# Levels ahead in two engines' orders, the first chunk's block results added by TensorE, and near copies shared between VectorE and ScalarE

**Trace summary.** How to read it: one execution, slowest core, us unless ns; L and a number is a source line. 1 busy time by engine, 2 the same in 40 slices (tenths; PEclk the granted TensorE clock), 3 DMA queues, 4 the chain that set the end, 5 groups by cost and what they waited for, 6 DMA issues and landing times.

```text
span 1050.3 us, 25193 instructions
## 1 busy us (share of the span) xinstructions
PE 1022.1 (97%) x10320; PEld 887.4 (84%) x10320; DVE 643.4 (61%) x1697; ACT 504.9 (48%) x1134; POOL 24.5 (2%) x48
## 2 busy tenths in 40 slices
PE   6989999999999999999999999999999999999998
PEld 6777788788788878888888888899998989999898
DVE  7998987888788878878866444343423424234332
ACT  6877765655555565556655434242322323233232
POOL 2011110000000000000000000000000000000000
PEclk9999999999999999999999999999999999999999
DMA  6641102111221212112100700001001010010000
GB/s 185 195 138 39 39 17 69 39 44 47 59 54 46 55 56 54 40 40 70 40 17 22 262 19 34 28 1 61 1 1 61 1 61 1 1 60 0 30 0 30
DMA packets 65695, 52.89 MB, mean 50 GB/s; under 512 B 29232, under 2 KB 58032, under 8 KB 65584
## 3 DMA queue, kind: packets, MB, share of 16 engines
q1 hardware_dynamic: 65152, 51.04, 16.5%
q10 hardware_dynamic: 432, 0.30, 0.1%
HBM read 41.88 MB, written 9.44 MB: 49 GB/s over the span
## 4 chain that ended last, share of the span: by engine, by line
PE 88%; DVE 5%; ACT 5%; issue 2%; POOL 0%; DVEq 0%; ACTq 0%; POOLq 0%
PE psum L828 25%; PE psum L830 25%; PE psum L829 25%; PE psum L659 3%; ACT rz L1016 2%; PE psum L651 2%; PE psum L732 2%; PE psum L737 1%; PE psum L766 1%; PE psum L721 1%; DVE rd L1362 1%; PE psum L803 1%; PE psum L807 1%; PE psum L696 0%; DVE a_blk L1329 0%
## 5 line engine op out<-in xcount | busy, mean ns | idle before, releaser
L991 ACT CAST g_hi<-g_full 128x512 fp32r<-128x512 f32 x120 | 74.5, 621 | 326.5 <-PE psum L830 194.0
L1519 DVE TENSOR_TENSOR g_lo<-g_full,g_hi 128x512 fp32r<-128x512 f32 x120 | 82.5, 688 | 209.3 <-ACT g_hi L991 209.3
L828 PE MATMUL psum<-x_hi,w_hi 128*128 128x512 f32 x432 | 172.0, 398 | 0.8 <-issue 0.8
L830 PE MATMUL psum<-x_hi,w_lo 128*128 128x512 f32 x432 | 168.5, 390 | 0.0
L829 PE MATMUL psum<-x_lo,w_hi 128*128 128x512 f32 x432 | 168.2, 389 | 0.0
L1016 ACT ACTIVATE rz<-rd,head_mask 96x256 f32<-96x256 f32 x220 | 99.6, 501 | 19.8 <-DVE rd L1362 19.7
L830 PEld LDWEIGHTS psum<-x_hi,w_lo 128*128 128x128 f32 x432 | 81.1, 188 | 17.5
L829 PEld LDWEIGHTS psum<-x_lo,w_hi 128*128 128x128 f32 x432 | 81.3, 188 | 16.4 <-issue 0.8
L828 PEld LDWEIGHTS psum<-x_hi,w_hi 128*128 128x128 f32 x432 | 81.2, 188 | 16.2 <-DVE state L1433 0.8
L828 PE MATMUL psum<-g_hi,w_hi 128*128 128x512 f32 x216 | 84.5, 391 | 0.0
L830 PE MATMUL psum<-g_hi,w_lo 128*128 128x512 f32 x216 | 84.1, 389 | 0.0
(11 more groups left out here) (150 smaller groups left out, 2112.8 us busy)
## 6 DMA issues: line engine op xcount, KB each, us to landing
w_raw<-in_moe_w_out SPq DMA_DIRECT2D x7, 768.0 KB, 6.2
vt<-in_v SPq DMA_DIRECT2D x48, 96.0 KB, 2.5
vn<-in_v SPq DMA_DIRECT2D x48, 96.0 KB, 2.6
x_scratch<-x_out SPq DMA_DIRECT2D x18, 256.0 KB, 2.3
x_in<-x_scratch SPq DMA_DIRECT2D x6, 768.0 KB, 4.8
out_y<-o_sb SPq DMA_DIRECT2D x5, 768.0 KB, 4.0
rt<-in_r SPq DMA_DIRECT2D x39, 96.0 KB
kt<-in_k SPq DMA_DIRECT2D x39, 96.0 KB
```

Of the source, the lines that this page charges most:

```text
L828: mm(o, a_hi, b_hi, start=first, stop=False, skip_group_check=True)
L830: return mm(o, a_lo, b_hi, start=False, stop=last, skip_group_check=True)
L991: return nc.scalar.copy(hi, src).then_inc(ready, 1)
L1519: return tt(lo, src, hi.bitcast(F32), SUB).then_inc(ready, 1)
```

**Starting point.**

| | before |
|---|---|
| median of 3 runs | 1054.08 us (1053.47 to 1054.89) |
| profiled execution | 1052.26 us, span 1050.3 us |
| TensorE matmul busy | 1022.1 us (97%) |
| VectorE busy | 643.4 us (61%) |
| ScalarE busy | 504.9 us (48%) |
| chain that ended last | PE 88%, DVE 5%, ACT 5%, issue 2% |
| granted TensorE clock | 1.00 in all stages |

**Task.**

```python
for t in range(S):                      # per batch b and head h, state is D x D
    cur = einsum('bhd,bhe->bhde', u * k[t], v[t])
    y[t] = einsum('bhd,bhde->bhe', r[t], state + cur)
    state = w[t][..., None] * state + einsum('bhd,bhe->bhde', k[t], v[t])
x = y.transpose(0, 2, 1, 3).reshape(3072, 384)
x = (sigmoid(x @ w_gate) * (x @ w_val)) @ w_out     # d_ff 1536
out = relu(x @ w_in) ** 2 @ w_out2                  # d_ff 2048
```

**Modification.** In the first chunk the products of values and weights that were added into `y_blk` by VectorE stay in a buffer of their own, and TensorE adds them in PSUM as it transposes. Level steps come earlier in the orders of VectorE and ScalarE. The copy of a finished tile out of PSUM moves from a chunk's end into the next chunk's second slot. The copies of level 4 into `att` (`h = 16`) move from VectorE to ScalarE. Weight pieces are loaded later. The first activation of ScalarE is a Sigmoid and no longer a copy. Two of the first chunk's splits of x move ahead of pair steps.

```diff
+        vtmp_early = Region(common.at).put("vtmp_early", [P, 6, DM])
-        PAIR_STEPS = ("rk0", "rk1", "rk0 u", "rk2", "rk3", "sums")
+        PAIR_STEPS = ("rk0", "rk1", "rk2", "rk3", "rk0 u", "sums")
 # hi_in_chunk: one split a slot
-            i = first + THIRDS + slot - FIRST_SPLIT_SLOT - 1
+            i = first + THIRDS + slot - FIRST_SPLIT_SLOT - 2
 # result_in_blocks; tmp is vtmp_early in the first chunk, part 1 isn't called there
+                tt(tmp[:, :, 5:6, :], vt[:, :, 0:1, :], weight(9, 10), ALU.mult
+                   ).then_inc(ysm.sem, 4 if in_first_chunk(n) else 1)
 # SyncE, early_window and chunk 1
-                for i in range(PARTS + 2 * n, min(PARTS + 2 * n + 2, NP1)):
-                    load_weights(i)
+                if n > 0:
+                    load_weights(PARTS + n - 1)
+            window(1, 0)
+            load_weights(2 * PARTS)
+            load_weights(2 * PARTS + 1)
+            window(1, 1)
+            load_weights(2 * PARTS + 2)
 # TensorE, transpose_x
+                if isinstance(c, int) and c == 0:
+                    for a, j in enumerate((1, 2, 3, 2, 3, 3)):
+                        nc.tensor.matmul(psum[:, bank, j * P:(j + 1) * P], vtmp_early[:, a, i * P:(i + 1) * P],
+                                         ident[:, :], is_transpose=True, start=False, stop=False,
+                                         skip_group_check=True)
 # TensorE, down
+                if f == 0:
+                    at_least(pe, x2_ready, m * KC)
 # ScalarE, attention
                     take_kg(n, FAR)
+                    set_aside(n, 2)
                 elif slot == 1:
-                    set_aside(n, 2)
+                    set_aside(n, 3)
                 elif slot == 2:
-                    set_aside(n, 3)
+                    set_aside(n, 4)
                 elif slot == 3:
-                    set_aside(n, 4)
                     set_aside(n, 5)
...
                 elif slot == 7:
                     take_keys(n)
+                    take_blocks_of_16(n)
 # ScalarE, first_slots
                 take_kg(c * G, FAR)
+                set_aside(c * G, 3)
                 feed(m, 0, 1)
-                set_aside(c * G, 3)
+                set_aside(c * G, 4)
+                if m > 0:
+                    store_tile(m - 1)
                 feed(m, 0, 2)
-                set_aside(c * G, 4)
+                set_aside(c * G, 5)
                 feed(m, 1, 1)
-                set_aside(c * G, 5)
                 set_aside(c * G, 6)
 # ScalarE, end of chunk; and ahead of first_chunk
-                store_tile(m)
-            copy(rz[2][:, 0, 0, 0:HALF], att[0:HD, 0, 0, 0:HALF])
+            nc.scalar.activation(rz[2][:, 0, 0, 0:HALF], att[0:HD, 0, 0, 0:HALF], ACT.Sigmoid)
 # VectorE, near_weights: no wait for far_ready, levels 2 and 3 in turns by rows; the h = 16 copies are gone
 # VectorE, attention
-                if slot == 0:
+                if slot == 0 and g == 0:
+                    ahead("rk0", "rw")
+                    next_level(n, 2)
+                    ahead("rk1", "ww", "rk0 u", "rk2")
+                    next_level(n, 3)
+                    ahead("rww", "kw", "rk3")
+                    next_level(n, 4)
+                elif slot == 0:
                     ahead("rk0", "rw", "rk1", "ww", "rk0 u", "rk2", "rww", "kw")
-                elif slot == 1:
-                    if g == 0:
-                        next_level(n, 2)
-                        next_level(n, 3)
-                    else:
-                        ahead("rk3", "sums")
+                elif slot == 1 and g > 0:
+                    next_level(n, 2)
+                    ahead("rk3")
+                elif slot == 2 and g == 0:
+                    feed_lo(m, FPU * g)
+                    ahead("sums")
+                    next_level(n, 5)
+                    ahead(*F_STEPS)
                 elif slot == 2:
...
+                    next_level(n, 3)
                     feed_lo(m, FPU * g)
+                    ahead("sums")
+                elif slot == 3 and g == 0:
                     ahead(*G_STEPS)
                 elif slot == 3:
                     next_level(n, 4)
+                    ahead(*F_STEPS)
                     next_level(n, 5)
+                    ahead(*G_STEPS)
                 elif slot == 4:
+                    if not (last and g == G - 1):
+                        dve.wait_ge(blk.sem, blk_after(n + 1, "sums"))
 # VectorE, first_chunk
                     result_in_blocks(dve, tt, n, 0, n, 0)
-                    result_in_blocks(dve, tt, n, 0, n, 1)
                     near_weights_early(n)
+                    if n == G - 1:
+                        split_x(0, 0)
+                        split_x(0, 1)
                     ahead(*PAIR_STEPS[len(first):])
...
-                split_tile(0)
+                split_x(0, 2)
```

More of the change, by code:

```diff
@@ L409, in hi_in_chunk @@
                 return range(first, first + THIRDS)
-            i = first + THIRDS + slot - FIRST_SPLIT_SLOT - 1
-            return range(i, i + 1) if slot > FIRST_SPLIT_SLOT and i < FIRST_SPLITS else range(0)
+            i = first + THIRDS + slot - FIRST_SPLIT_SLOT - 2
+            return range(i, i + 1) if slot > FIRST_SPLIT_SLOT + 1 and i < FIRST_SPLITS else range(0)
         X3_SPLIT_AT = 6
@@ L427, in result_in_blocks @@
             y = y_blk[:, :, g * HD:(g + 1) * HD].rearrange("p j (h e) -> p h j e", h=2)
+            tmp = (vtmp_early[:, :, g * HD:(g + 1) * HD].rearrange("p a (h e) -> p h a e", h=2)
+                   if in_first_chunk(n) else vtmp[:, :, :, :])
             a = a_blk[:, g % 2, :].rearrange("p (h a) -> p h a", h=2)
@@ L441, in result_in_blocks @@
                 tt(y, vt[:, :, :, :], weight(0, 4), ALU.mult).then_inc(ysm.sem, 1)
-                tt(vtmp[:, :, 0:3, :], vt[:, :, 0:3, :], weight(4, 7), ALU.mult).then_inc(ysm.sem, 1)
-                tt(vtmp[:, :, 3:5, :], vt[:, :, 0:2, :], weight(7, 9), ALU.mult).then_inc(ysm.sem, 1)
-                tt(vtmp[:, :, 5:6, :], vt[:, :, 0:1, :], weight(9, 10), ALU.mult).then_inc(ysm.sem, 1)
+                tt(tmp[:, :, 0:3, :], vt[:, :, 0:3, :], weight(4, 7), ALU.mult).then_inc(ysm.sem, 1)
+                tt(tmp[:, :, 3:5, :], vt[:, :, 0:2, :], weight(7, 9), ALU.mult).then_inc(ysm.sem, 1)
+                tt(tmp[:, :, 5:6, :], vt[:, :, 0:1, :], weight(9, 10), ALU.mult
+                   ).then_inc(ysm.sem, 4 if in_first_chunk(n) else 1)
             else:
@@ L544, in _ @@
                 early_window(n)
-            for g in range(G):
-                window(1, g)
+            window(1, 0)
[3 more added lines that the diff above has]
+            load_weights(2 * PARTS + 2)
+            window(1, 2)
+            window(1, 3)
             store_x2(0)
@@ L1050, in take_kg, with take_blocks_of_16, take_far @@
                      ).then_inc(taken_k.sem, 1)
-            def take_far(n):
+            def take_blocks_of_16(n):
+                h = 16
+                for i in range(HALF // h):
+                    t = 2 * h * i + h
+                    act.wait_ge(near.sem, near.after(n, 3 * i + 3))
+                    last = copy(att[2 * h * i:t, :, :, t:t + h].rearrange("p b h t -> p (b h) t"),
+                                psum[2 * h * i:t, FAR, far_16(0, B)].rearrange("p (x t) -> p x t", x=2 * B))
+                last.then_inc(far_ready, 1)
+            def take_far(n, last_part):
                 act.wait_ge(lev_done, n + 1)
@@ L1064, in take_far @@
                                         "p (x t) -> p x t", x=4))
-                last.then_inc(far_ready, 1)
+                if last_part:
+                    last.then_inc(far_ready, 1)
             def take_keys(n):
@@ L1097, in attention @@
                 elif slot == 6:
-                    take_far(n)
+                    take_far(n, last_part=False)
                 elif slot == 7:
                     take_keys(n)
+                    take_blocks_of_16(n)
                 elif slot == 8:
@@ L1136, in first_chunk @@
                         take_totals(n + 1, TB_EARLY)
-                    take_far(n)
+                    take_far(n, last_part=True)
                 take_keys(G - 1)
@@ L1257, in _ @@
                     feed(m, f, part)
+                    if f == 0 and part == 1:
+                        store_tile(m - 1)
                     for i in splits_at_end(f, part):
@@ L1325, in work_in_blocks @@
                     elif name == "sums":
-                        after("rk3")
+                        after(blk_order(n)[blk_order(n).index("sums") - 1])
                         if blk_order(n) is EARLY_ORDER:
@@ L1381, in near_weights @@
                 wait_for(lev_done, n + 1)
-                wait_for(far_ready, n + 1)
-                for i, h in enumerate((4, 8)):
-                    for q in range(4):
+                for q in range(4):
+                    for i, h in enumerate((4, 8)):
                         rows = slice(32 * q, 32 * q + 32)
@@ L1392, in near_weights @@
```

(47 more changed lines are left out.)

**Effect.** New time over old: 0.9968, so close to no change.

| | before | changed |
|---|---|---|
| median of 10 runs each | 1054.01 us (1052.57 to 1056.87) | 1051.05 us (1049.13 to 1052.98) |
| ratio, 95% interval | | 0.9968 (0.9958 to 0.9978) |
| span of the profiled execution | 1050.3 us | 1048.1 us |
| VectorE busy | 643.4 us | 613.4 us |
| ScalarE busy | 504.9 us | 518.2 us |

What follows compares the result with a forecast made beforehand. VectorE and ScalarE alternating over levels were taken to bound the first chunk and later chunks' starts, TensorE the rest. First chunk 3.0 + chunk starts 5.5 - g_full 0.5 = 8.0 us off 1054.1: 1046.1 us, range 1040.5 to 1052.0.

Steps and rivals of the forecast that it cites:

- TensorE's waits for ks at the chunk starts shrink by three quarters: Later chunks' starts: five waits (5.7 us) and the longest, 1.7 us, shrink by three quarters, 5.5 us off.
- the product g_full stands behind level 4 in VectorE's order: Chunk starts: this VectorE product comes after level 4 with below 1 us of slack, so 0.5 us is taken back.
- the later slots of a head pair aren't waited for: Later slots of a head pair, like near copies shared with ScalarE: no wait there, so nothing gained.
- The wait for g_full that it feared: Each chunk's start, strongest way to slower: g_full and g_lo late, TensorE stalls 1.5 us five times; slower had chance 0.05.
- the additions leave VectorE: First chunk: y_blk adds leave VectorE, 4.3 us over four head pairs, 3.6 us kept; net 3.0 us off after added transposes.
- the last six transposes: First chunk's end: of TensorE's 18 added transposes only these lie at the end, costing an estimated 0.6 us.
- the twelve that were to fall into idle time: First chunk: TensorE's added transposes that do not lie at the end; the forecast charged no time for them.

**Why the prediction named the right side and missed the size.**

The main cause of the gain: at the start of chunks 1 to 5 the levels begin earlier in the orders of ScalarE and VectorE, in chunks 2 to 5 without ScalarE's three copies of a finished tile ahead of them, so TensorE, which waited there for the last ks copy, reaches the pair products (the matmuls of rz and ks) sooner, by 7.0 us in all with one later place in chunk 1. Three causes of like size made it 3 us and not 8 us. Of each 1.0 us so gained in chunks 2 to 5, 0.7 us came back one step later as a wait for VectorE's state update, 2.8 us in all where 0.5 us had been forecast. The first chunk gave 0.4 us instead of 3.0 us. And TensorE's loop jumps, which the forecast left out, cost 2.2 us more in the profiled execution. In the list, "kg" stands for TensorE's transposes of kg at a chunk's start.

- Forecast: TensorE's waits for ks at the chunk starts shrink by three quarters, 5.5 us off. The mechanism was right, its size too small: the waits are gone. From kg to the pair products it takes 10.9 us instead of 11.9 us in chunks 2 to 5 and instead of 12.6 us in chunk 1, and chunk 1's next interval is 1.14 us shorter, 6.97 us in all. With the copies alone put back at the chunk's end the kernel took 1053.45 us, a ratio of 0.9992 to the kernel before against the 0.9968 of the whole change, and in chunks 2 and 5 the 1.0 us was back, though as a wait for another VectorE product (g_full, the product of the gated block) and not for ks. In chunks 3 and 4 longer idle times at the loop's jumps covered it. Chunk 1 has no finished tile; its 1.7 us come from the earlier levels and from a table load of 1.28 us on ScalarE that is no longer there, and these two were not told apart.
- Forecast: the product g_full stands behind level 4 in VectorE's order, 0.5 us back; the later slots of a head pair aren't waited for, nothing. This step failed, in place and size. In the changed kernel no wait for g_full is recorded; at chunk 3's start it was ready 0.1 us ahead of its matmul. TensorE reaches the pair products 1.0 us sooner, but VectorE, which updates the state behind the block additions, gets there only 0.35 us sooner (15.58 us instead of 15.93 us behind kg in chunk 3). The interval between the first two pair products grew from 24.0 to 24.7 us in each of chunks 2 to 5. With the state update alone put ahead of those additions it was 23.9 to 24.1 us, TensorE's waits for the state (2.6 us in six) were gone, and the kernel took 1044.03 us; of the 6.0 us between the spans 4.7 us are this wait, 1.6 us of them in chunk 1, and the rest cheaper jumps less a longer first chunk. The forecast took a removed wait for gain without asking when the next input would be there. The wait for g_full that it feared exists too: with the tile's copies at the chunk's end and level 4 ahead, TensorE waited for g_full twice, 1.3 us in all.
- Not in the forecast: TensorE's loop over chunks 2 to 4. At its two jumps TensorE stood idle 0.8 and 1.0 us in the kernel before, put down to VectorE in the profile, and 1.8 and 2.0 us in the changed one, with every input there. With the loop written out in the changed kernel both idle times vanished (3.9 us) and it took 1046.23 us. Written out in the kernel before, both vanished too, but other idle times of 1.5 us appeared in the straight code, and the gain could not be told from noise (1053.05 us, ratio 0.9967 to 1.0004). The Trainium skill, page "Advanced Engine Details and Errata", section Control Flow Timing, has an unconditional branch at about 51 ns and a compare-and-branch at about 108 ns. TensorE's idle time at this loop's jumps is far longer, 0.8 to 2.9 us each, and the measurement decides. Why a jump costs 1 us in one kernel and 2 us in another stays open: without the five fillers of the first chunk, and with nothing else changed, the two intervals with the jumps were 1.7 us shorter. So it is not shown that the change made them dearer, and that the other executions of the changed kernel paid as much as the profiled one is inferred from its median.
- Forecast: the additions leave VectorE, of their 4.3 us 3.6 us are kept; 0.6 us for the last six transposes: 3.0 us off. This step failed too, with 0.4 us measured; three terms were off. A round is the work on one of the four head pairs. From the first pair products to the last round's level 6 the gain was 2.55 us and not 3.6 us. By VectorE's level 6 products the way to the second head pair gave 0.2 us of it and the other two 1.2 us each; on the first, VectorE stood waiting 1.12 us for ScalarE, which had copied weights for their split before it turned to the level. At the end of the last round the change cost 1.3 us and not 0.6 us. The last six transposes took 0.66 us, near the 0.6 us forecast, but the twelve that were to fall into idle time stood, with five fillers, ahead of the products that the round's end waits for; without those fillers the interval fell from 10.61 to 9.60 us. And 0.84 us were lost ahead of the first products, to slower fillers at the start, which the changed kernel with its loop written out does not show. With the additions back on VectorE the first chunk was 1.0 us longer, and the kernel took 1050.40 us, no loss in the total.

The sum by the traces: 0.4 + 7.0 - 2.8 - 2.2 - 0.1 = 2.3 us, against 2.2 us in the spans and 3.0 us in the medians.

**What to carry to other kernels.**

Before a removed wait is counted as gain, look up when every other engine has ready what the waiting engine needs next: here 1.0 us of wait was worth 0.3 us until VectorE's order was changed too. Work given to an idle engine is free only if the engine idles ahead of the product that others wait for, so look at its queue in that very round, fillers included. Where an engine's loop jumps, read the idle time with care: the releaser named there may have nothing to do with it, and writing the loop out tells.

**What the runs showed of the hardware.**

- The jump of TensorE's loop leaves it idle for 0.8 to 2.9 us, and kernels with the same TensorE loop show 0.8 us as well as 1.9 us. In the traces the costly jumps (changed kernel; copies at the chunk's end) have two instruction packets on the DMA queues 4 to 5 us ahead of the work behind the jump, the cheap ones a single packet about 3 us ahead. That the packets are the cause was not tried.
- TensorE also stands idle inside straight code with no releaser. The kernel before with its loop written out shows 0.7 and 0.8 us of this in chunks 2 and 3, and 2.5 and 3.3 us in the first chunk of an execution that took 1058.62 us, where the median of ten was 1053.05 us.
- The 24 filler matmuls at the start took 4.62 us before and 5.46 us in the changed kernel, but 4.28 us in the changed kernel with its loop written out, which starts alike. In the changed kernel TensorE's granted clock then fell to 0.50 (1.2 GHz), after it had been busy for 0.60 of 2.00 us; with its loop written out it fell to 0.50 too, after 0.23 of 2.00 us. In the kernel before it stayed at 1.00, though TensorE had been busy for only 0.10 us of the same stretch, so what makes it fall is not shown. The fall cost the first chunk nothing that can be seen: from the first pair products to level 6 of the first head pair it took 8.32 us in the changed kernel and 8.44 us before. In the rows below, of the changed kernel, a stretch is followed by its length, TensorE's busy time and instructions, the granted clock, the DMA share and GB/s:

```profile
9.00:11.00 2.00, 0.60 (x6) 1.00 0.83 182
11.00:13.00 2.00, 1.26 (x36) 0.76 0.80 178
13.00:15.00 2.00, 2.00 (x39) 0.50 0.97 353
15.00:17.00 2.00, 2.00 (x45) 0.88 1.03 380
```

- Both kernels load an activation table for 1.28 us at the start. The kernel before loads another for 1.28 us at 73.64 us, ahead of its first Sigmoid; with a Sigmoid as the first activation there is none, and the copies in between go on undisturbed.
